# Twelve tiles of 256 rows for eight of 384, in a kernel of attention, gated convolution and feed-forward

**Profiler page.** The page is one execution under the profiler, slowest core; times in us unless marked ns, Lnnn a source line. Parts: engine busy times, 40 slices in busy tenths (PEclk is TensorE's granted clock), DMA queues, the critical chain, the costliest instruction groups (busy, mean ns, idle before and its releaser), DMA issues.

```text
span 768.9 us, 14056 instructions
## 1 busy us (share of the span) xinstructions
PE 743.4 (97%) x5904; PEld 665.1 (87%) x5904; DVE 397.4 (52%) x796; ACT 210.8 (27%) x380; POOL 134.0 (17%) x130
## 2 busy tenths in 40 slices
PE   3879999999999999999999999999999999999998
PEld 3859887789988899888988889888998899889897
DVE  4777875566435564366544664356643655123112
ACT  3554533223121323123221232212322223111110
POOL 3424433211110111101120111201111011110000
PEclk9999999999999999999999999999999999999999
DMA  9536954375243442345324552426523433225341
GB/s 326 172 104 200 342 162 161 110 234 165 83 138 115 174 157 89 112 151 196 107 82 151 177 180 83 137 90 200 165 83 103 136 103 105 83 83 165 123 136 69
DMA packets 37870, 110.56 MB, mean 144 GB/s; under 512 B 4528, under 2 KB 4656, under 8 KB 37808
## 3 DMA queue, kind: packets, MB, share of 16 engines
q1 hardware_dynamic: 37808, 109.67, 43.4%
HBM read 94.97 MB, written 14.68 MB: 143 GB/s over the span
## 4 chain that ended last, share of the span: by engine, by line
PE 90%; DVE 6%; issue 1%; ACT 1%; DMA 1%; SPq 0%; POOL 0%; ACTq 0%; DVEq 0%; POOLq 0%
PE acc L418 12%; PE z L418 12%; PE z L420 11%; PE z L419 11%; PE acc L420 11%; PE acc L419 11%; PE m L420 5%; PE m L418 5%; PE m L419 5%; PE m L478 3%; PE scores L434 2%; DVE w_lo L795 1%; DVE gate_xn L885 1%; DMA k<-in_k_t 1%; PE scores L551 1%
## 5 line engine op out<-in xcount | busy, mean ns | idle before, releaser
L919 DVE SCALAR_TENSOR_TENSOR hid_lo<-z,hid_hi 128x384 fp32r<-128x384 f32 x128 | 71.3, 557 | 273.1 <-ACT hid_hi L713 272.8
L418 PE MATMUL z<-xt_hi,w_hi 128*128 128x384 f32 x512 | 173.8, 340 | 2.5 <-DVE xt_lo L914 2.1
L420 PE MATMUL z<-xt_hi,w_lo 128*128 128x384 f32 x512 | 172.7, 337 | 0.0
L419 PE MATMUL z<-xt_lo,w_hi 128*128 128x384 f32 x512 | 172.5, 337 | 0.0
L713 ACT ACTIVATE hid_hi<-z 128x384 fp32r<-128x384 f32 x128 | 62.8, 491 | 358.4 <-PE z L420 358.3
L418 PE MATMUL acc<-w,hid_hi 128*128 128x512 f32 x384 | 154.4, 402 | 0.0
L420 PE MATMUL acc<-w,hid_lo 128*128 128x512 f32 x384 | 152.2, 396 | 0.0
L419 PE MATMUL acc<-w,hid_hi 128*128 128x512 f32 x384 | 151.9, 396 | 0.0
L418 PEld LDWEIGHTS z<-xt_hi,w_hi 128*128 128x128 f32 x512 | 96.4, 188 | 9.2 <-DVE xt_lo L914 2.4
L419 PEld LDWEIGHTS z<-xt_lo,w_hi 128*128 128x128 f32 x512 | 96.4, 188 | 5.3
L420 PEld LDWEIGHTS z<-xt_hi,w_lo 128*128 128x128 f32 x512 | 96.5, 189 | 0.0
(11 more groups left out here) (126 smaller groups left out, 805.2 us busy)
## 6 DMA issues: line engine op xcount, KB each, us to landing
w<-w_kept SPq DMA_DIRECT2D x112, 512.0 KB, 3.3
k<-in_k_t SPq DMA_DIRECT2D x23, 384.0 KB, 5.7
w_kept<-w SPq DMA_DIRECT2D x16, 512.0 KB, 5.2
v<-in_v_w SPq DMA_DIRECT2D x20, 384.0 KB, 5.0
out_y<-y SPq DMA_DIRECT2D x24, 256.0 KB, 4.4
q<-in_q_t SPq DMA_DIRECT2D x23, 256.0 KB, 5.1
stage<-in_w SPq DMA_DIRECT2D x18, 256.0 KB, 4.4
y<-in_w SPq DMA_DIRECT2D x14, 256.0 KB, 4.1
```

The costliest lines, as they stand in the source:

```text
L418: pe.matmul(dst, sh, mh, start=first, stop=False)
L419: pe.matmul(dst, sh, ml, start=False, stop=False)
L420: return pe.matmul(dst, sl, mh, start=False, stop=last)
L919: dve.scalar_tensor_tensor(hid_lo[j % 2][:], z[:, j % 2, 0:TILE], 0.0, hid_hi[j % 2][:].bitcast(F32), ALU.max, ALU.subtract).then_inc(hidl ...
```

**Old kernel.**

| | before |
|---|---|
| median of 3 runs | 769.66 us (768.2 to 770.69) |
| profiled execution, its own time | 770.67 us |
| its span in the trace | 768.9 us |
| granted TensorE clock, mean | 0.995 |
| PE (TensorE matmul) busy | 743.4 us, 97% |
| DVE (VectorE) busy | 397.4 us, 52% |
| ACT (ScalarE) busy | 210.8 us, 27% |
| POOL (GpSimd) busy | 134.0 us, 17% |
| DMA | 110.56 MB, 43.4% of 16 engines |
| PE share of the chain that ended last | 90% |

**Reference program.**

```python
def _attn_ref(q, k, v, mem_k, mem_v):        # chunks of 32 queries
    for c in range(S // 32):
        window = rows max(0, 32*c - 16) .. min(S, 32*c + 40)
        scores = 1/sqrt(64) * q_c @ concat([mem_k, k[window]]).T
        a = exp(scores - max); a = a / (sum(a) + 1e-9)
        out[chunk] = a @ concat([mem_v, v[window]])

def _moe_ref(x, w_val, conv_w, w_out):       # weights 512x512
    gate = sigmoid(causal convolution of x along the rows, 5 taps, each column by itself)
    return (gate * (x @ w_val)) @ w_out

def _moe2_ref(x, g_ln, w_ch1, w_ch2):        # 512x2048, 2048x512
    xn = (x - mean) / sqrt(var + 1e-6) * g_ln
    return x + relu(xn @ w_ch1) @ w_ch2
```

**Change tried.**

`TILE` becomes 256 rows (`SUB` 2) and there are twelve tiles. The start works on two units of attention for three; the third buffer that a third unit borrowed (`home`, parts of `gate_xn` and `y`) is gone. The step tables are set again, among others those of tile 0, and the loads at the beginning and the copies and splits of the start stand in another order. The staging buffers for pieces of `w_1` in the loop go from three to two with `SUB`. `up` and `val` move 256 columns, `down` has two groups of three matmuls in a step, and `w_2` is read from HBM eleven times for seven.

```diff
-TILE = 384
-NT = B * S // TILE
-SUB = TILE // P
+SUBS = [2] * 12
+NT = len(SUBS)
+SUB = max(SUBS)
+TILE = SUB * P
+FROM = [sum(SUBS[:t]) for t in range(NT + 1)]
+BATCH = S // P
+START = SUBS[0]
...
 def pv_at(t):
-    b = SUB * (t + 1)
-    return {1: 3, 3: 4, 6: 5, 11: 6} if t == 0 else {0: b + 1, 3: b + 2, 10: b + 3}
+    b = FROM[t + 1]
+    if t == 0:
+        return {2: b, 4: b + 1, 10: b + 2}
+    if SUBS[t + 1:t + 2] == [2]:
+        return {0: b + 1, 10: b + 2}
...
 def conv_at(t):
-    return {6 + j: j for j in range(KB)} if t == 0 else {4 + j: j for j in range(KB)}
+    first = 3 if SUBS[t:t + 2] == [2, 2] and t > 0 else 4
+    return {first + j: j for j in range(KB)}
...
-W1_AT = {0: 2, 2: 2, 3: 2, 5: 2, 8: 1, 9: 1, 10: 1, 11: 1}
+W1_AT = {0: 2, 1: 1, 2: 1, 3: 1, 5: 1, 6: 1, 7: 1, 8: 1, 9: 1, 10: 1, 11: 1}
...
             def up(t, j):
                 for k in range(KB):
-                    last = three(z[:, j % 2, 0:TILE], [w[:, k, cols] for w in w1], (xt_hi[:, k, :], xt_lo[:, k, :]),
-                                 k == 0, k == KB - 1)
+                    last = three(z[:, j % 2, 0:wide(t)], [w[:, k, cols] for w in w1],
+                                 (xt_hi[:, k, 0:wide(t)], xt_lo[:, k, 0:wide(t)]), k == 0, k == KB - 1)
...
             def down(t, j):
-                for s in range(SUB):
+                for s in range(SUBS[t]):
...
             qk(0)
             qk(1)
-            qk(2)
-            for U in range(SUB):
+            for U in range(START):
                 transpose_first(U)
+            for U in range(START):
                 pv_first(U)
             val_first()
```

More of the change, by code:

```diff
@@ L33 @@
 HH = H // 2
-assert WIN == 2 * CHUNK and PAIR == 3 * CHUNK and TILE == SUB * P
+assert WIN == 2 * CHUNK and PAIR == 3 * CHUNK and UNITS * P == B * S
 EARLY = 3 * KB
@@ L42, with tile_of, wide, taps_at @@
 LO_ON_DVE = {2, 3, *range(2 * KB, PIECES)}
-FIRST = SUB + 1
+FIRST = START + 1
 FIRST_HEADS = [0, 2, 1, 3, 4, 6, 5, 7]
-def pv_at(t):
-    b = SUB * (t + 1)
-    return {1: 3, 3: 4, 6: 5, 11: 6} if t == 0 else {0: b + 1, 3: b + 2, 10: b + 3}
+def tile_of(U):
+    n = max(t for t in range(NT) if FROM[t] <= U)
+    return n, U - FROM[n]
+def wide(n):
+    return SUBS[n] * P
+def pv_at(t):
+    b = FROM[t + 1]
[3 more added lines that the diff above has]
+        return {0: b + 1, 10: b + 2}
+    return {0: b + 1, 4 if SUBS[t] == 2 else 3: b + 2, 10: b + 3}
 def qk_at(t):
-    b = SUB * (t + 1)
-    return {0: 4, 3: 5, 6: 6, 11: 7} if t == 0 else {0: b + 2, 3: b + 3, 10: b + 4}
+    return {0: START + 1, 4: START + 2, 10: START + 3} if t == 0 else {s: U + 1 for s, U in pv_at(t).items()}
 def inverses_at(t):
-    b = SUB * (t + 1)
-    return {1: 4, 4: 5, 7: 6, 12: 7} if t == 0 else {1: b + 2, 4: b + 3, 11: b + 4}
+    return {s + 1: U for s, U in qk_at(t).items()}
 def transposes_at(t):
-    b = SUB * (t + 1)
+    b = FROM[t + 1]
     both = (0, 1)
-    return {1: (4, both), 4: (5, both), 10: (6, both), 13: (7, (0,)), 14: (7, (1,))} if t == 0 else {
-        1: (b + 2, both), 8: (b + 3, (0,)), 9: (b + 3, (1,)), 13: (b + 4, (0,)), 14: (b + 4, (1,))}
+    if t == 0:
+        return {2: (b + 1, (0,)), 3: (b + 1, (1,)), 8: (b + 2, (0,)), 9: (b + 2, (1,)), 13: (b + 3, (0,)), 14: (b + 3, (1,))}
+    if SUBS[t + 1:t + 2] == [2]:
+        return {8: (b + 2, (0,)), 9: (b + 2, (1,)), 13: (b + 3, (0,)), 14: (b + 3, (1,))}
+    first = {2: (b + 2, (0,)), 3: (b + 2, (1,))} if SUBS[t] == 2 else {1: (b + 2, both)}
+    return first | {8: (b + 3, (0,)), 9: (b + 3, (1,)), 13: (b + 4, (0,)), 14: (b + 4, (1,))}
+def taps_at(t):
+    return 2 if SUBS[t:t + 2] == [2, 2] and t > 0 else 4 if SUBS[t] == 2 else 3
 def conv_at(t):
-    return {6 + j: j for j in range(KB)} if t == 0 else {4 + j: j for j in range(KB)}
-def taps_at(t):
-    return 6 if t == 0 else 3
+    first = 3 if SUBS[t:t + 2] == [2, 2] and t > 0 else 4
+    return {first + j: j for j in range(KB)}
 def sigmoid_at(t):
@@ L86, in val_at @@
 def val_at(t):
-    return {7 + j: j for j in range(KB)} if t == 0 else {6 + j: j for j in range(KB)}
+    return {s + 2: j for s, j in conv_at(t).items()}
 def project_at(t):
-    return {12 + s: s for s in range(SUB)} if t == 0 else {11 + s: s for s in range(SUB)}
+    return {11 + s: s for s in range(SUBS[t + 1])} if t + 1 < NT else {}
 def norm_at(t):
     return {s + 1: sub for s, sub in project_at(t).items()}
-W1_AT = {0: 2, 2: 2, 3: 2, 5: 2, 8: 1, 9: 1, 10: 1, 11: 1}
+W1_AT = {0: 2, 1: 1, 2: 1, 3: 1, 5: 1, 6: 1, 7: 1, 8: 1, 9: 1, 10: 1, 11: 1}
 assert EARLY + sum(W1_AT.values()) == PIECES
@@ L159, in build @@
         raw = [y[1][:, r, :] for r in range(SUB)] + [stage[:, r, :] for r in range(RING)]
[L162 to L166, removed]
         def q_of(U):
-            return gate_xn[:, 0:HH * P].rearrange("p (h n) -> p h n", h=HH) if U == 2 else qs[U % 2][:, :, :]
+            return qs[U % 2][:, :, :]
         def k_of(U):
-            return gate_xn[:, HH * P:HH * (P + 2 * PAIR)].rearrange("p (h n) -> p h n", h=HH) if U == 2 else (
-                ks[U % 2][:, :, :])
+            return ks[U % 2][:, :, :]
         def v_first_of(U):
-            flat = y[0][:, 0:2, :].rearrange("p a n -> p (a n)") if U == 2 else vs[U % 2][:, :]
-            return flat.rearrange("p (c h d) -> p c h d", c=CPU, h=HH)
+            return vs[U % 2][:, :].rearrange("p (c h d) -> p c h d", c=CPU, h=HH)
         def v_of(U):
@@ L182, in probs_of, with gate @@
         def probs_of(U):
-            return y[0][:, 2, :].rearrange("p (h k) -> p h k", h=H) if U == 2 else probs[U % 2][:, :, :]
-        def gate(j):
-            return gate_xn[:, j * TILE:(j + 1) * TILE]
+            return probs[U % 2][:, :, :]
+        def gate(n, j):
+            return gate_xn[:, j * TILE:j * TILE + wide(n)]
         def xn(s, cols=slice(0, DM)):
             return gate_xn[:, s * DM + cols.start:s * DM + cols.stop]
-        acc = [bank(f"acc_{s}") for s in range(SUB)]
+        acc = [bank(f"acc_{s}") for s in range(3)]
         z = two_banks("z")
@@ L215, in conv_acc @@
         def conv_acc(n, j):
-            return z[:, j % 2, 0:TILE] if n == 0 else gate(j)
+            return z[:, j % 2, 0:wide(0)] if n == 0 else gate(n, j)
         def val_bank(n, j):
-            return scores[:, j - 1, 0:TILE] if n == 0 and j in (1, 2) else m1[:, 0:TILE]
+            if n == 0:
+                return [scores[:, 0, 0:wide(0)], scores[:, 1, 0:wide(0)], m1[:, 0:wide(0)], acc[2][:, 0:wide(0)]][j]
+            return m1[:, 0:wide(n)]
         def y_bank(n, s):
@@ L239, in build @@
         raw_in = [sem(f"raw_in_{r}") for r in range(STAGE)]
-        qk_in = [sem(f"qk_in_{r}") for r in range(3)]
-        v_in = [sem(f"v_in_{r}") for r in range(3)]
+        qk_in = [sem(f"qk_in_{r}") for r in range(2)]
+        v_in = [sem(f"v_in_{r}") for r in range(2)]
         w2_raw_in = [sem(f"w2_raw_in_{r}") for r in range(RING)]
@@ L272, in masks_before @@
         def masks_before(U):
-            return sum(u % (2 * SUB) in (0, 2 * SUB - 1) for u in range(U))
+            return sum(u % BATCH in (0, BATCH - 1) for u in range(U))
         def lo_wait(eng, n):
@@ L294, in probs_read, with stored_before @@
                 eng.wait_ge(pt_done, U - FIRST + 1)
[L296 to L301, removed]
+        def stored_before(n):
+            return 16 * sum(SUBS[m] for m in range(n) if m % 2 == n % 2)
         def piece(n):
@@ L356, in store @@
             def store(t):
-                for s in range(SUB):
-                    sp.wait_ge(acc_free, SUB * t + s + 1)
-                    sp.dma_start(out[t * SUB + s], y[t % 2][:, s, :]).then_inc(y_out[t % 2], 16)
+                for s in range(SUBS[t]):
+                    sp.wait_ge(acc_free, FROM[t] + s + 1)
+                    sp.dma_start(out[FROM[t] + s], y[t % 2][:, s, :]).then_inc(y_out[t % 2], 16)
             load_qk(0)
             load_qk(1)
-            load_qk(2)
             sp.dma_start(ident[:], ident_in).then_inc(ident_here, 16)
             load_v(0)
-            load_piece(0)
             load_v(1)
-            load_piece(1)
+            for n in range(KB):
+                load_piece(n)
             sp.dma_start(conv[:], conv_t).then_inc(conv_here, 16)
             sp.dma_start(g_ln[:], g_t).then_inc(gain_here, 16)
-            load_piece(2)
-            load_piece(3)
-            load_v(2)
             for n in range(KB, 2 * KB):
                 load_piece(n)
+            load_qk(2)
             load_qk(3)
@@ L378, in _ @@
                 load_piece(n)
+            load_v(2)
             load_v(3)
-            load_qk(4)
             load_piece(EARLY - 1)
-            load_v(4)
-            load_w2_raw(2)
-            load_w2_raw(3)
+            for J in range(RING):
+                load_w2_raw(J)
             for n in range(EARLY, EARLY + SUB):
                 load_piece(n)
-            load_w2_raw(0)
-            load_w2_raw(1)
-            load_qk(5)
+            load_qk(4)
             w1_next = EARLY + SUB
```

(164 more changed lines are left out.)

125 lines of the change are left out of this document (55 added, 70 removed).

**Forecast.** TensorE was taken to bound the loop, its work per row unchanged. Start 11 us and end 0.7 us shorter, against 8 us moved into the loop, gained 4 us, less some 1 us in tile 0: 766.5 us, 757 to 790.

**Effect.** The edit cost 0.58% of the run time.

The changed kernel takes 774.47 us (median of 5 runs, 773.42 to 775.14) against 770.32 us for the kernel before: a ratio of 1.0058, 95% interval 1.0041 to 1.0075. It is slower by about 4 us. The forecast was 766.5 us.

The account below looks back on a forecast made before the run.

Parts of the forecast that it names:

- That a 256-column matmul costs two thirds of a 384-column one: In the loop: 0.45 ns per column, so 0.116 us for 256 columns against 0.173 us for 384; bare step 2.8 us.
- The rival named then: up and val: weight load not fully hidden, 0.130 us per matmul gives about 806 us, 0.120 gives 778; slower overall 0.40.
- The start, one unit less: Before the loop: two attention units for three shrink the 45 us from attention to loop by a quarter, 11 us.
- The unit moved into the loop: In the loop: one unit's val, project, pv and qk move in from the start, adding together about 8 us.
- The end: After the loop: the last tile has one residual less, saving about 0.7 us.
- the 4 us that the forecast reckoned with: Whole kernel: gain from the shorter start and end after the unit moved into the loop, before tile 0's allowance.
- Tile 0: the term that failed: First loop tile: VectorE's fixed weight splits in two thirds of the time and tighter copies cost some 1 us extra.
- The loads: DMA: denser w_2 reads, eleven for seven, stay below the rate that the beginning reaches.

**Why the prediction was wrong.**

The forecast was 766.5 us, some 3 us faster; the kernel became about 4 us slower (770.32 to 774.47 us).

**That a 256-column matmul costs two thirds of a 384-column one: right.** A bare step of the loop went from 4.17 to 2.76 us, 0.114 us per matmul where 0.116 was forecast. The rival named then, a weight load of 128 columns that is not hidden behind 256 columns, would have shown as a longer step in every tile; a steady tile takes 60.59 us for 256 rows and 91.08 us for 384, the same per row. The Trainium skill ("TensorE: Matmul & The Clock Gate", section "LDWEIGHTS (loading the stationary operand)") gives a load as its columns divided by 1.2 in nanoseconds; 128 columns would be 107 ns, an estimate from that page. The trace is in line with it: 109 ns per transpose that has a load of its own, though it doesn't tell the load from the transpose there.

**The start, one unit less: right within 2 us, from a misread row.** It was forecast 11 us shorter, a quarter of the stretch from attention to the loop, and is 12.8 us shorter (the loop begins at 40.22 us for 53.06). The forecast took 8.18 us for the beginning of attention; that row of the chain is the second unit's, and the first unit's matmuls start at 4.60 us (5.30 us after the change). So the stretch shrank by 13.5 us, from 48.5 to 34.9. The order of loads, copies and splits in the start was changed with it, and no run tells the shares apart. The unit moved into the loop was put at 8 us; the loop apart from tile 0's loss grew by 6.9. The end was put 0.7 us shorter, and is. These three terms give 6.7 us faster, more than the 4 us that the forecast reckoned with.

**Tile 0: the term that failed.** The forecast allowed "some 1 us beyond what tile 0 loses already" for VectorE's fixed weight splits in two thirds of the time and for less room for the copies between `up` and `down`. It measured 9.4 us: tile 0, the first tile of the loop, was 10.95 us longer than a steady tile before and is 20.37 us longer now. TensorE is idle there for 10.2 us (3.3 before); most of the rest is its clock, 0.92 in the mean for 0.97, with 5.5 us more at half clock (an estimate of some 2.7 us). That alone turns 6.7 us faster into 2.7 us slower, the difference of the two traces.

The cause is shown for about half of these 9.4 us: the low-part weight splits, 4.9 us in the traces (3.4 us by the measured times, uncertain by some 2 us). Tile 0 has work that does not shrink with the tile: the low parts of twelve pieces of w_1 on VectorE and of sixteen blocks of w_2 on GpSimd. GpSimd's operations, 1.3 us each, held TensorE directly for little, 1.0 us in step 1 and 0.2 us in one more wait; above all they hold VectorE up: a split of w_1 on VectorE took 1213 ns in the mean in tile 0 (938 before the change), and 765 ns once GpSimd's splits of w_2 were cut to 8 columns. The Trainium skill ("SBUF — State Buffer", section "Who interferes with whom") says that a VectorE instruction with two inputs in SBUF contends with a GpSimd instruction that reads SBUF. The traces agree: an operation on 8 columns took 0.22 us with GpSimd idle and 0.74 us beside it. With the low-part splits cut on both engines the changed kernel fell by 0.84 points, to 767.72 us, and TensorE's idle time in its tile 0 from 10.2 to 3.4 us; the same cut gave the kernel before only 0.40 points. By an estimate, TensorE's own work in tile 0 was some 94 us before (a steady 91.08 us and one unit's attention more) and is some 64 us now (a steady 60.59 us and the same). The kernel before covered the splits in that time and 8 us more; the changed one stretched to 81 us, 17 more.

The forecast named VectorE's shortage of time but set 1 us for it without a sum from rows. VectorE's share of busy time would not have shown it either: it is no more than 71% of tile 0 even now (57.4 of 81 us). What binds is local: from 63.6 to 79.0 us, in steps 4 to 7, VectorE is busy or held up for 13.2 of 15.4 us, while TensorE's work in steps 5 and 6 is 2.76 and 4.18 us, and then `val` waits 3.8 us for a gate.

**What else the tile lost.** The two staging buffers that went with the tile width (three before) were taken for a detail and not priced. With a third put back, the kernel measured 1.0022 for 1.0058 of the kernel before, and its trace loses the 1.3 us that TensorE waited in step 2 behind a late load of w_1. The third buffer and the smaller splits were not run together, so their sum is not measured; in the traces about 3 us of tile 0's added loss remain after the splits and the staging buffer are counted (9.4 less 4.9 less 1.3). With the splits cut, TensorE still waits 1.0 us in step 4 (`pv` waits for the transposes of probabilities), 1.3 us in step 7 (`val` waits for the gate) and 1.0 us in tile 1. The clock has no part in this rest: with the splits cut, both kernels have 5.5 us at half clock in tile 0. That the order of attention and gate in these shorter steps causes the waits is argued from the trace; no run moved that order, so the cause of this part stays open. One order that was moved, ScalarE's rounding of the gated values put a step later, gave 774.06 us, no change.

**The loads: right.** Reads of w_2 grew from seven to eleven times and the moved bytes from 110.56 to 144.15 MB, and no steady tile of the changed kernel waits for them.

**What to carry to other kernels.**

When a tile is made smaller, look at the one tile that also carries the fixed work, and compare by step, engine by engine, what must be done between two uses by TensorE: a share of busy time over the tile hides a stretch that is full. Count an operation by its length beside the other engines that run there, not by its length alone. Buffers whose number is tied to the tile width are part of the change, and should be priced too.

**What the runs showed of the hardware.**

GpSimd's operations lengthen VectorE's operations beside them up to about three times: of one row of four taps, two took 1.16 and 1.41 us, beside GpSimd's scaling of probabilities and its split of w_2, where a tap takes 0.48. The profile counts VectorE as busy all the while: twelve splits of w_1 stand there with 14.5 us, and with 9.1 us once GpSimd's splits were cut.

A wait of TensorE can cost more than its length. In tile 0 of the changed kernel the granted clock was at half (1.2 of 2.4 GHz) from 38.9 to 45.7 us, after TensorE had mostly waited ahead of the loop (busy for 1.15 of the 4.1 us from 34.0 to 38.1), from 62.8 to 66.2 us, after the wait of 2.1 us that ended at 62.11, and from 79.9 to 83.3 us, after the wait of 3.8 us that ended at 79.08 (windows of the kernel after; columns as above):

```profile
38.90:45.70 6.80, 5.48 (x83) 5.09 (x84) 4.43 (x10) 5.46 (x9) 0.56 (x1) 0.50 0.72 230
...
62.80:66.20 3.40, 3.40 (x84) 2.82 (x80) 2.15 (x4) 1.89 (x5) 1.18 (x1) 0.50 0.97 296
66.20:79.90 13.70, 9.91 (x70) 9.10 (x69) 11.19 (x21) 6.74 (x14) 4.35 (x5) 1.00 0.75 248
79.90:83.30 3.40, 3.40 (x13) 2.97 (x12) 2.62 (x5) 1.29 (x3) 1.67 (x2) 0.51 0.70 276
```

With the low-part splits on VectorE and GpSimd cut to 8 columns, the two later stretches are gone with the long waits, and the mean clock of tile 0 is 0.96.
